# A chunked delta-rule recurrence before two MLPs on one core: two recurrence steps per stage, group 0 spread over more banks, the first MLP's gate partly moved to ScalarE

## The chip, the cores and the metric

The kernel runs on one NeuronCore of a Trainium2 chip. Its engines are TensorE (PE), VectorE (DVE), ScalarE (ACT), GpSimd (POOL) and SyncE (SP), which here only issues DMAs. Each engine works through its own list of instructions in the order in which they are written, and engines wait for each other on semaphores. The metric is the device time of one execution in microseconds; of the kernel before, three runs took 1158.55, 1160.21 and 1163.09 us, median 1160.21.

## The reference

```python
for t in range(S):                                   # B, H, S, D = 4, 8, 768, 48
    kt, vt, bt = (k_n[:, :, t], v[:, :, t], beta[:, :, t, None])      # k_n: k over its norm
    y[:, :, t] = np.einsum('bhd,bhde->bhe', q[:, :, t], state)
    v_old = np.einsum('bhde,bhd->bhe', state, kt)
    state = state + bt[:, :, :, None] * np.einsum('bhd,bhe->bhde', kt, vt - v_old)
# x: y as (3072 tokens, 384)
h = x @ w_in1                                        # 384 -> 2048
g = np.where(h >= 1, h, np.where(h <= -1, 0.0, (h + 1) ** 2 / 4))
x = g @ w_out1                                       # 2048 -> 384
h = x @ w_in2
return (h * np.clip(h + 3.0, 0.0, 6.0) / 6.0) @ w_out2
```

All of it is float32.

## The kernel before

Time is cut into six groups of 128 tokens per batch; a group is the source of one tile of 512 tokens for the MLPs (128 of each of four batches). A group has eight steps: four batches, two chunks of 64 tokens, all eight heads in a step (four pairs of heads, one on partitions 0 to 63, one on 64 to 127). Step t of a batch needs the state that step t - 4 left, so four steps in a row are of different batches.

The recurrence is solved in chunks. For a group, TensorE forms Gram blocks of the keys (`gram`, L266, four a group), ScalarE copies them (`gram_out`, L483), and VectorE inverts 128 x 32 small triangular systems (`inv_step`, L624): four transposes of the copy in (L635), a scaling (L637), 31 times a product and an addition (L645, L649), a last scaling (L639), and four transposes out (`invert_out`, L681). The 64-token inverse is made of two 32-token ones by a coupling in two products (`cross_a`, `cross_b`, L303 and L313), each copied by ScalarE (L498, L504). A step then has `state_product` (L293, with VectorE's subtraction, L717), `masked` (L283, the masked product of keys and queries, L712), `update_product` (L322), `output_and_state` (L335, with VectorE's addition to the state, L726) and `transpose_y` (L351), whose result ScalarE and VectorE write as high and low part of the MLP's input (L523, L735).

The MLPs work in hidden blocks of 128 of the 2048 features: `hidden` (L361) has nine matmuls of 512 columns (three slices of the input by three products of high and low parts), `project` (L377) nine more into three banks `ybank`. Between them stands the gate: ScalarE computes `ua` and `ub` (L537), VectorE `gp`, `gf`, the rounded part `ghi` and the rest `glo` (L743). MLP 1 on tile g - 1 runs in the same loop as the recurrence on group g. For the first tile ScalarE and GpSimd split each weight block into high and low parts (L530, L878); SyncE stores them to DRAM and reads them back for later tiles.

Of eight PSUM banks three are `ybank`, two `hbank`, and P, Q, R belong to the recurrence. In group 0, where no MLP runs, odd steps use two of the `ybank` (`first_banks`, L175). The order of the work is written out by hand: in each step of groups 1 to 5 TensorE does the pieces of the recurrence between hidden and projection pieces (L441 to L479), and VectorE fills the room between its gate's operations with a fixed number of inversion steps of the next group (`shares`, `filler`, L775 to L789).

After the last group a second block of code runs tile 5 of MLP 1 and the six tiles of MLP 2 with four hidden banks.

## Time and profile before

| | |
|---|---|
| Profiled execution | 1161.85 us, of which the span is 1160.1 us |
| Median of three runs | 1160.21 us |
| TensorE busy | 1075.4 us, 93% |
| VectorE busy | 810.0 us, 70% |
| ScalarE busy | 385.5 us, 33% |
| GpSimd busy | 131.4 us, 11% |
| Mean granted clock of TensorE | 0.945 |
| First hidden block starts | at 113.86 us |

The span runs from the first to the last instruction. Busy is the time in which an engine has work in hand; TensorE's matmuls are pipelined, so its busy share is not its share of peak. A record of a float32 matmul appears twice, so eight matmuls of a step's piece are 16 records. A clock of 1.00 is 2.4 GHz, one of 0.50 is 1.2 GHz. Names of tiles are given without buffer numbers.

### The profile page before, as it was taken

How to read it: one execution, taken by the hardware profiler on the slowest of the kernel's cores; microseconds unless marked ns; L12 is line 12 of the kernel's file. 1: busy time of each engine (PE TensorE's matmuls, PEld its weight loads, DVE VectorE, ACT ScalarE, POOL GpSimd, SP SyncE). 2: the span in 40 equal slices, each digit the busy share in tenths (PEclk: the TensorE clock that was granted, in tenths of full speed). 3: DMA queues.
4: the chain of work that ended last, by engine and by line, in shares of the span. 5: the costliest groups of instructions: out<-in, count | busy, mean ns of one | idle time of the engine just before them, and what ended most of it. 6: DMA issues, size and time to landing. Idle time of an engine off the chain costs nothing. (4 is left out here: it accounts for less than half of the span.)

```text
span 1160.1 us, 22232 instructions
## 1 busy us (share of the span) xinstructions
PE 1075.4 (93%) x9424; PEld 857.2 (74%) x9424; DVE 810.0 (70%) x1512; ACT 385.5 (33%) x882; POOL 131.4 (11%) x114
## 2 busy tenths in 40 slices
PE   6069989999999999999989999999999999999998
PEld 5057767677777777777767777788888888888886
DVE  7989799977897788778865549975454444445443
ACT  3033434333333333333333235343333323233322
POOL 1522232210001000100000005320000000000000
PEclk8555999989999999999989999999999999999999
DMA  6015455554455445544545547700000000000000
GB/s 259 0 49 197 167 180 183 180 212 146 149 155 192 142 147 153 189 146 151 156 126 156 154 139 260 242 28 1 28 1 1 28 1 28 1 28 1 28 1 28
DMA packets 43746, 128.51 MB, mean 111 GB/s; under 512 B 5632, under 2 KB 5760, under 8 KB 43648
## 3 DMA queue, kind: packets, MB, share of 16 engines
q1 hardware_dynamic: 43648, 127.09, 33.6%
q8 instruction: 75, 1.23, 0.4%
q14 instruction: 23, 0.19, 0.1%
HBM read 109.77 MB, written 17.30 MB: 110 GB/s over the span
## 5 line engine op out<-in xcount | busy, mean ns | idle before, releaser
L1063 DVE SCALAR_TENSOR_TENSOR gf<-ua,ub 128x512 f32<-128x512 f32 x96 | 66.5, 692 | 196.2 <-ACT ub L1021 196.2
L388 PE MATMUL ybank<-ghi,wpair 128*128 128x512 f32 x240 | 107.3, 447 | 4.8 <-DVE ghi L754 4.8
L372 PE MATMUL hbank<-xhi,wpair 128*128 128x512 f32 x240 | 106.2, 443 | 0.9 <-DVE xlo L740 0.9
L374 PE MATMUL hbank<-xhi,wpair 128*128 128x512 f32 x240 | 97.9, 408 | 0.0
L539 ACT ACTIVATE ua<-hbank 128x512 f32<-128x512 f32 x80 | 47.2, 591 | 150.6 <-PE hbank L374 150.6
L373 PE MATMUL hbank<-xlo,wpair 128*128 128x512 f32 x240 | 97.0, 404 | 0.0
L389 PE MATMUL ybank<-ghi,wpair 128*128 128x512 f32 x240 | 94.6, 394 | 0.0
L1068 DVE TENSOR_TENSOR glo<-gf,ghi 128x512 fp32r<-128x512 f32 x112 | 89.8, 802 | 3.9
L987 PE MATMUL ybank<-ghi,w2hi 128*128 128x512 f32 x216 | 84.1, 389 | 0.0
L988 PE MATMUL ybank<-ghi,w2lo 128*128 128x512 f32 x216 | 84.1, 389 | 0.0
L746 DVE SCALAR_TENSOR_TENSOR gp<-ua 128x512 f32<-128x512 f32 x80 | 58.9, 736 | 34.0 <-ACT ub L540 33.6
L394 PE MATMUL ybank<-glo,wpair 128*128 128x512 f32 x240 | 80.6, 393 | 0.2
L1020 ACT ACTIVATE ua<-hbank 128x512 f32<-128x512 f32 x48 | 28.7, 598 | 142.2 <-PE hbank L974 142.2
L732 DVE TENSOR_TENSOR Sst<-Sst,R 48x192 f32<-48x192 f32 x88 | 30.8, 350 | 59.7 <-PE R L347 58.9
L875 POOL TENSOR_TENSOR vn<-kc,nnat 128x192 f32<-128x192 f32 x48 | 29.9, 624 | 347.4 <-PEq L281 315.3
L649 DVE TENSOR_TENSOR Tb<-Tb,prod 128x31 f32<-128x31 f32 (+15 forms) x155 | 61.6, 397 | 3.0
L992 PE MATMUL ybank<-glo,w2hi 128*128 128x512 f32 x216 | 60.7, 389 | 0.0
L645 DVE TENSOR_TENSOR prod<-Nb,Tb 128x31 f32<-128x31 f32 (+15 forms) x155 | 58.0, 374 | 3.0
L750 DVE TENSOR_TENSOR gf<-gp,ub 128x512 f32<-128x512 f32 x80 | 57.9, 724 | 1.6
L388 PEld LDWEIGHTS ybank<-ghi,wpair 128*128 128x128 f32 x240 | 44.8, 187 | 16.3 <-DVE ghi L754 5.6
L757 DVE TENSOR_TENSOR glo<-gf,ghi 128x512 fp32r<-128x512 f32 x80 | 55.3, 691 | 1.7
L372 PEld LDWEIGHTS hbank<-xhi,wpair 128*128 128x128 f32 x240 | 46.8, 195 | 12.9 <-issue 1.1
(182 smaller groups left out, 2460.1 us busy)
## 6 DMA issues: line engine op xcount, KB each, us to landing
wpair<-wsplit SPq DMA_DIRECT2D x160, 384.0 KB, 3.1
kc<-chain_in SPq DMA_DIRECT2D x48, 448.0 KB, 4.0
wraw<-w_mlp SPq DMA_DIRECT2D x32, 384.0 KB, 4.6
wsplit<-wpair SPq DMA_DIRECT2D x16, 768.0 KB, 4.1
kblk<-k_block SPq DMA_DIRECT2D x6, 768.0 KB, 7.0
out_t<-x SPq DMA_DIRECT2D x6, 768.0 KB, 3.3
kg<-gram_in SPq DMA_DIRECT2D x16, 256.0 KB, 4.7
x<-gram_in SPq DMA_DIRECT2D x2, 768.0 KB, 6.2
```

Of the source, the lines that this page charges most:

```text
L372: e.matmul(hbank[F % 2][:, :], wh[:, 0, c], xhi[x][:, k, :], start=k == 0, stop=False)
L373: e.matmul(hbank[F % 2][:, :], wh[:, 0, c], xlo[x][:, k, :], start=False, stop=False)
L374: m = e.matmul(hbank[F % 2][:, :], wl[:, 0, c], xhi[x][:, k, :], start=False, stop=k == KC - 1)
L388: e.matmul(ybank[k][:, :], wh[:, 1, c], ghi[F % 2][:, :], start=f == 0, stop=False)
L389: e.matmul(ybank[k][:, :], wl[:, 1, c], ghi[F % 2][:, :], start=False, stop=False)
L394: m = e.matmul(ybank[k][:, :], wh[:, 1, c], glo[F % 2][:, :], start=False, stop=f == NF - 1)
L649: m = e.tensor_tensor(tb[:, lo:HC, 0:w], tb[:, lo:HC, 0:w], pr, ALU.add)
L987: e.matmul(ybank[k][:, :], wh[:, 1, c], ghi[f % 4][:, :], start=f == 0, stop=False)
L988: e.matmul(ybank[k][:, :], wl[:, 1, c], ghi[f % 4][:, :], start=False, stop=False)
L992: mm = e.matmul(ybank[k][:, :], wh[:, 1, c], glo[f % 4][:, :], start=False, stop=f == NF - 1)
L1063: e.scalar_tensor_tensor(gi[:, :], ua[i][:, :], 6.0, ub[i][:, :], ALU.min, ALU.mult)\
L1068: e.tensor_tensor(glo[i][:, :], gi[:, :], ghi[i][:, :].bitcast(fp32), ALU.subtract).then_inc(glo_sb, 1)
```

## The change

Pairs. Two consecutive steps (2q and 2q + 1, of different batches) go together as pair q: each piece of the recurrence is issued for both, each copy or elementwise operation takes both in one instruction. P and R become one tensor `PR` of two banks, one for each step of the pair, and the coupling uses its last 128 columns; Q takes the mask product, the update, the state increment and the transposes in turn. Chain rows `kc` are loaded by pairs into two buffers (before: by steps into four).

Order. The MLP's work is numbered in units (`unit`): hidden and projection blocks in turn. `place` says after how many units each piece of a pair stands; all engines follow it. In tile 0, 12 units (`LEAD`) go first without a step, then each pair has five units; later each pair has eight. Gram blocks are formed two groups ahead (before: one), so that group 2's are formed in group 0.

Group 0. Pairs of odd q use the MLP's bank pair `HB` and `ybank2`, so that two pairs (four steps) go side by side. Its coupling is done for all four pairs at once: one product into `HB`, one copy, one product into `PR`, one copy.

Inversion. ScalarE writes the Gram blocks in the form in which one transpose brings them in (six activations a block instead of one). The four transposes out are steps of the inversion; the first of them, of the part that `cross_a` reads, signals by itself. `fill_share` gives out the steps by a cost and a due phase, at most four or five units of cost at once.

Gate of MLP 1. ScalarE computes relu(0.5 - 0.5 h), relu(1 - that) and its square, each in place, waiting for the one before; VectorE takes the maximum with h, then the rounded part and the rest. `gp` and one VectorE operation go. The same gate stands in the last block of code for tile 5.

```diff
+        def unit(i):
+
+
+            tile, r = divmod(i, 2 * NF)
+            if r == 0 or r % 2:
+                if r < 2 * NF - 1:
+                    return "h", NF * tile + (r + 1) // 2
+                return "p", NF * tile + NF - 1
+            return "p", NF * tile + r // 2 - 1
+
+        def place(g, j):
+
+
+            first = 2 * NF * (g - 1)
+            if g == 1:
+                b = first + LEAD + 5 * j
+                return b, b, b + 1, b + 2, b + 3, b + 4
+            if j == 0:
+                return first - 1, first + 1, first + 2, first + 4, first + 5, first + 7
+            b = first + 8 * j
+            return b, b, b + 1, b + 3, b + 4, b + 6
...
+        def rooms(q):
+
+            return (HB, ybank[2]) if second(q) else (PR, Q)
...
+            def load_chain(q):
+                if q >= 2:
+                    e.wait_ge(sd_mm, q - 1)
+                e.dma_start(kc[:, 2 * (q % 2):2 * (q % 2) + 2, :],
+                            chain_in[2 * q * 128:(2 * q + 2) * 128, :].rearrange("(s p) c -> p s c", p=128))\
...
+            load_chain(2)
+            load_chain(3)
+            load_gram(2 * GB + 4)
+            load_gram(2 * GB + 5)
+            load_chain(4)
+            load_chain(5)
+            units_to(LEAD)
...
-
-            for s in range(SL):
-                if s >= B:
-                    state_product(s, first_banks(s)[0])
-                elif s >= 2:
-                    e.wait_ge(s_sb, s - 1)
-                cross_a(s, first_banks(s)[1])
-                if s:
-                    output_and_state(s - 1, x1_mt[:, NP * (s - 1):NP * s, :], *first_banks(s - 1))
...
-                cross_b(s, first_banks(s)[1])
-                if s:
-                    transpose_y(s - 1)
-                update_product(s, first_banks(s)[1])
...
+            first_cross_a()
+            e.wait_ge(mt_raw, GQ)
+            first_cross_b()
+            for q in range(0, GQ, 2):
+                for r in (q, q + 1):
+                    update_product(r)
+                for j in (q, q + 1):
+                    gram_to(2 * GB + j, ybank[j % 2])
+                for r in (q, q + 1):
+                    output_and_state(r)
+                if q + 2 < GQ:
+                    for r in (q + 2, q + 3):
+                        state_product(r)
+                for r in (q, q + 1):
+                    transpose_y(r)
+            e.wait_ge(gram_sb, 3 * GB)
+            units_to(LEAD - 2)
+            cross_a(GQ, True)
+            units_to(LEAD)
+            cross_b(GQ)
...
-                for s in range(SL):
-                    t = SL * g + s
-                    if s == 0:
-                        hidden(tile, 0)
-                        if ahead:
-                            gram_q(GB * (g + 1))
-                    state_product(t, P)
...
-                        chain_rows(t + 1)
-                        masked(t + 1, kc[(t + 1) % KCR])
-                    if s:
-                        hidden(tile, 2 * s)
-                    cross_a(t, R)
-                    if s == 0:
-                        hidden(tile, 1)
-                    else:
-                        project(tile, 2 * s - 1, FULL[:2])
...
-                    cross_b(t, R)
...
-                    else:
-                        project(tile, 2 * s - 1, FULL[2:])
-                        transpose_y(t - 1)
-                    update_product(t, R)
-                    if s == 0:
-                        project(tile, 0, FULL[:2])
-                    else:
-                        hidden(tile, 2 * s + 1)
-                    output_and_state(t, MT[t % 2], P, R)
-                    if s:
-                        project(tile, 2 * s, FULL[:2])
...
-                    project(tile, 2 * s, FULL[2:])
...
+                for j in range(GQ):
+                    q = GQ * g + j
+                    s0, kq, gr, up, st, tr = place(g, j)
+                    units_to(s0)
+                    state_product(q)
+                    units_to(kq)
+                    masked(q, Q, rows_of(q))
+                    units_to(gr)
+                    if g + 2 < NG:
+                        gram_to(GB * (g + 2) + j, Q)
+                    units_to(up)
+                    update_product(q)
+                    if q + 1 < NQ:
+                        cross_a(q + 1, False)
+                    units_to(st)
+                    output_and_state(q)
+                    if q + 1 < NQ:
+                        cross_b(q + 1)
+                    units_to(tr)
+                    transpose_y(q)
+            units_to(2 * NF * (NG - 1))
...
-                j = n % GB
...
+                if n % GB == 0:
+                    e.wait_ge(nb_in, g)
+                u = slice(2 * NP * (n % GB), 2 * NP * (n % GB + 1))
+                blocks = src[:, :].rearrange("p (u c) -> p u c", c=C)
+                for quad in range(4):
+                    a, c = HC * quad, HC * (quad % 2)
+                    e.activation(KD[a:a + HC, u, :], blocks[a:a + HC, :, c:c + HC], ACT.Copy)
+                for a in (HC, C + HC):
+                    m = e.activation(KO[g % 3][a:a + HC, u, :], blocks[a:a + HC, :, 0:HC], ACT.Copy)
+                m.then_inc(gram_sb, 1)
...
-                e.activation(ua[F % 2][:, :], hbank[F % 2][:, :], ACT.Relu, scale=0.5, bias=0.5)
-                e.activation(ub[F % 2][:, :], hbank[F % 2][:, :], ACT.Relu, scale=0.5, bias=-0.5).then_inc(u12_sb, 1)
+                u = ua[F % 2][:, :]
+                then(e.activation(u, hbank[F % 2][:, :], ACT.Relu, scale=-0.5, bias=0.5))
+                then(e.activation(u, u, ACT.Relu, scale=-1.0, bias=1.0))
+                e.activation(u, u, ACT.Square).then_inc(u_in, 1)
...
+                if n == 1:
+                    e.wait_ge(nb_in, g + 1)
+                    e.wait_ge(gam_rdy, g + 1)
                     e.wait_ge(tb_zero, g + 1)
...
+                elif n >= INV:
+                    if n == INV:
+                        e.transpose(xh[:, :, HC:C].rearrange("p u i -> p i u"), tij).then_inc(xh_rdy, 1)
+                    elif n == INV + 1:
+                        if g:
+                            e.wait_ge(x12_mm, GQ * g)
+                        e.transpose(TH[:, :, :].rearrange("p u j -> p j u"), tji).then_inc(th_rdy, 1)
+                    elif n == INV + 2:
+                        e.transpose(xh[0:32, :, 0:HC].rearrange("p u i -> p i u"), tij[0:32])
+                    else:
+                        e.transpose(xh[64:96, :, 0:HC].rearrange("p u i -> p i u"), tij[64:96]).then_inc(xt_rdy, 1)
+                    return
...
+            def fill_share(g, share, most=1000):
+
+                end = inv_at[2] + most
+                while inv_at[0] == g and g < NG and inv_at[2] < min(share * INV_COST, end):
+                    inv_step(g, inv_at[1])
+                    inv_at[2] += inv_cost(inv_at[1])
+                    inv_at[1] += 1
+                    if inv_at[1] == STEPS:
+                        inv_at[0], inv_at[1], inv_at[2] = g + 1, 0, 0
+
+            def finish(g):
+                fill_share(g, 2.0)
+
+            def fill_at(phase):
+
+
+                for g in range(2, NG):
+                    a, b = max(GQ * g - 4.6, GQ), GQ * g - 0.9
+                    fill_share(g, min((phase - a) / (b - a), 2.0), 4)
+
+            def phase_of(i):
+                tile, r = divmod(i, 2 * NF)
+                return GQ + (r - LEAD) / 5 if tile == 0 else GQ * (tile + 1) + r / 8
...
             def gate(F, fill):
+
                 i = F % 2
-                e.wait_ge(u12_sb, F + 1)
-                signal(e.scalar_tensor_tensor(gp[:, :], ua[i][:, :], 1.0, ua[i][:, :], ALU.min, ALU.mult))
-                at = own[0]
-                fill()
-                e.wait_ge(dve_own, at)
-                signal(e.tensor_tensor(gf[i][:, :], gp[:, :], ub[i][:, :], ALU.add))
-                at = own[0]
-                fill()
-                e.wait_ge(dve_own, at)
+                e.wait_ge(u_in, F + 1)
+                e.tensor_tensor(gf[i][:, :], ua[i][:, :], hbank[i][:, :], ALU.max).then_inc(gf_sb, 1)
+                fill(0.0)
+                e.wait_ge(gf_sb, F + 1)
                 e.tensor_copy(ghi[i][:, :], gf[i][:, :]).then_inc(ghi_sb, 1)
-                fill()
+                fill(0.5)
                 e.wait_ge(ghi_sb, F + 1)
                 e.tensor_tensor(glo[i][:, :], gf[i][:, :], ghi[i][:, :].bitcast(fp32), ALU.subtract)\
                     .then_inc(glo_sb, 1)
-                fill()
-
-            then(e.memset(XH[:, :, :], 0.0))
+                fill(1.0)
...
+            for q in range(0, GQ, 2):
+                at0 = (0.30, 0.56)[q // 2]
+                for r in (0, 1):
+                    if q:
+                        fill_share(1, 0.47 + 0.05 * r)
+                        state_product(q + r)
+                for r in (0, 1):
+                    fill_share(1, at0 + 0.05 * r)
+                    state(q + r)
+                for r in (0, 1):
+                    fill_share(1, at0 + 0.10 + 0.03 * r)
+                    transposed(q + r)
...
+                ahead = g + 2 < NG
+                for j in range(GQ):
+                    q = GQ * g + j
+                    s0, kq, gr, up, st, tr = place(g, j)
+                    units_to(s0 - 1)
+                    state_product(q)
+                    if j == 0:
+                        fill_share(g + 1, 0.01)
+                    units_to(kq - 1)
+                    masked(q)
+                    fill_at(phase_of(kq))
+                    if ahead and j == 2:
+                        norm(g + 2)
+                    units_to(up - 1)
+                    if ahead and j < 2:
+                        norm_half(g + 2, j)
+                        if j == 1:
+                            norm_root(g + 2)
+                    if j == GQ - 1:
+                        finish(g + 1)
+                    units_to(st - 1)
+                    state(q)
+                    fill_at(phase_of(st))
+                    units_to(tr - 1)
+                    transposed(q)
+                    fill_at(phase_of(tr))
```

TensorE in group 0, before: from the update product of step 1 to the output of step 3. `Us` are the updates, `XH` the inverse, `KK` the Gram copy, `Yt` the output to be transposed.

```order
L331 MATMUL ybank<-vn,XH 64x48 x8
L309 MATMUL R<-XH,KK 32x32 x8
L342 MATMUL ybank<-Us,x 64x48 x8
L347 MATMUL ybank<-Us,kc 48x48 x8
L318 MATMUL R<-Fs,TH 32x32 x8
L355 MATMUL Q<-ident,Yt 128x128
L356 MATMUL Q<-ident,Yt 64x64
L357 MATMUL Q<-ident,Yt 64x64
L331 MATMUL R<-vn,XH 64x48 x8
L309 MATMUL ybank<-XH,KK 32x32 x8
L342 MATMUL P<-Us,x 64x48 x8
```

Each update follows the transposes of the step before it, and each coupling stands in two halves around an output.

The same engine and place now: the common coupling (x64 each), two pairs' updates, two Gram blocks of group 2, two pairs' outputs and states. `HB`, `PR` and `ybank` are banks, `x` is scratch in the buffer of the later results.

```order
L380 MATMUL HB<-XH,KO 32x32 x64
L392 MATMUL PR<-x,TH 32x32 x64
L439 MATMUL Q<-vn,XH 64x48 x16
L439 MATMUL ybank<-x,XH 64x48 x16
L331 MATMUL ybank<-kg 64x64 x32
L458 MATMUL PR<-Us,x 64x48 x16
L466 MATMUL Q<-Us,kc 48x48 x16
L458 MATMUL HB<-x 64x48 x16
L466 MATMUL ybank<-x,kc 48x48 x16
L351 MATMUL PR<-Sst,kc 128x96 x8
```

The coupling of a step stood between other steps' pieces; it now stands ahead of all.

TensorE in a late tile, before: the last part of a hidden block, then a piece of coupling and an update, part of a projection, output and state, the start of the rest of the projection.

```order
L374 MATMUL hbank<-xhi,wpair 128x512
L318 MATMUL R<-Fs,TH 32x32 x8
L331 MATMUL R<-Rs,XH 64x48 x8
L388 MATMUL ybank<-ghi,wpair 128x512
L389 MATMUL ybank<-ghi,wpair 128x512
L388 MATMUL ybank<-ghi,wpair 128x512
L389 MATMUL ybank<-ghi,wpair 128x512
L394 MATMUL ybank<-glo,wpair 128x512 x2
L342 MATMUL P<-Us,MT 64x48 x8
L347 MATMUL R<-Us,kc 48x48 x8
L388 MATMUL ybank<-ghi,wpair 128x512
L389 MATMUL ybank<-ghi,wpair 128x512
```

The projection is cut in two around the small matmuls.

TensorE in a late tile now: update and first coupling of a pair, a whole projection, then output, state and second coupling.

```order
L439 MATMUL Q<-Rs,XH 64x48 x16
L407 MATMUL PR<-XH,KO 32x32 x16
L511 MATMUL ybank<-ghi,wpair 128x512
L512 MATMUL ybank<-ghi,wpair 128x512
L511 MATMUL ybank<-ghi,wpair 128x512
L512 MATMUL ybank<-ghi,wpair 128x512
L511 MATMUL ybank<-ghi,wpair 128x512
L512 MATMUL ybank<-ghi,wpair 128x512
L516 MATMUL ybank<-glo,wpair 128x512 x3
L458 MATMUL PR<-Us,MT 64x48 x16
L466 MATMUL Q<-Us,kc 48x48 x16
L420 MATMUL PR<-Fs,TH 32x32 x16
```

Each x16 is two steps' work where x8 was one's, and projections are no longer cut in two.

VectorE in a late tile, before: a gate with inversion steps (L645, L649) between its four operations, then the low part of a step.

```order
L746 SCALAR_TENSOR_TENSOR gp<-ua 128x512
L645 TENSOR_TENSOR prod<-Nb,Tb 128x231
L649 TENSOR_TENSOR Tb<-Tb,prod 128x11x21
L750 TENSOR_TENSOR gf<-gp,ub 128x512
L645 TENSOR_TENSOR prod<-Nb,Tb 128x220
L754 CAST ghi<-gf 128x512
L649 TENSOR_TENSOR Tb<-Tb,prod 128x10x22
L645 TENSOR_TENSOR prod<-Nb,Tb 128x207
L757 TENSOR_TENSOR glo<-gf,ghi 128x512
L649 TENSOR_TENSOR Tb<-Tb,prod 128x9x23
L645 TENSOR_TENSOR prod<-Nb,Tb 128x192
L740 TENSOR_TENSOR xlo<-Q,xhi 128x3x64
```

Seven inversion steps stand inside and behind this one gate.

VectorE now: a gate, the pair's subtraction and mask, and inversion steps (L825, L829) between them.

```order
L950 TENSOR_TENSOR gf<-ua,HB 128x512
L953 CAST ghi<-gf 128x512
L829 TENSOR_TENSOR Tb<-Tb,prod 128x7x25
L956 TENSOR_TENSOR glo<-gf,ghi 128x512
L825 TENSOR_TENSOR prod<-Nb,Tb 128x156
L829 TENSOR_TENSOR Tb<-Tb,prod 128x6x26
L923 TENSOR_TENSOR Rs<-vn,PR 64x384 x2
L913 TENSOR_TENSOR MT<-Q,mask 128x512
L825 TENSOR_TENSOR prod<-Nb,Tb 128x135
L829 TENSOR_TENSOR Tb<-Tb,prod 128x5x27
L825 TENSOR_TENSOR prod<-Nb,Tb 128x112
L829 TENSOR_TENSOR Tb<-Tb,prod 128x4x28
```

The gate has three operations, `Rs` and `MT` are written for both steps at once, and one inversion step, not three, stands before the gate's last operation.

## Rows read from the trace of the kernel before

**Rows 1.** Windows by stretch: length, busy time of five engines (instructions), clock, DMA share, GB/s.

```profile
57.50:113.86 56.36, 42.64 (x728) 36.50 (x729) 48.89 (x113) 20.53 (x67) 12.75 (x13) 0.50 0.34 111
113.86:237.16 123.30, 115.80 (x1288) 86.76 (x1289) 111.61 (x196) 47.49 (x115) 33.82 (x25) 0.96 0.53 182
237.16:353.52 116.36, 112.26 (x1290) 86.71 (x1288) 96.02 (x196) 38.60 (x104) 9.01 (x12) 0.97 0.52 164
353.52:582.25 228.73, 221.40 (x2577) 170.66 (x2576) 190.57 (x391) 77.21 (x208) 17.63 (x25) 0.99 0.51 160
582.25:692.95 110.70, 106.05 (x1145) 81.20 (x1144) 64.01 (x115) 36.49 (x100) 3.85 (x7) 0.97 0.48 143
692.95:1160.10 467.15, 458.69 (x2016) 377.85 (x2016) 247.93 (x358) 155.08 (x270) 33.31 (x16) 1.00 0.13 45
```

**Rows 2.** Window of the last stretch, TensorE alone.

```profile
800.00:900.00 100.00, 100.00 (x443) 1.00 0.02 8
```

**Rows 3.** TensorE in order of time, one step of group 3: start, us, line, tiles.

```profile
413.19 1.03 PE L298 MATMUL P<-Sst,kc 112*128 112x96 f32 x8
414.15 0.68 PE L288 MATMUL Q<-kc 48*64 48x64 f32 x16
414.76 0.50 PE L372 MATMUL hbank<-xhi,wpair 128*128 128x512 f32 x1
...
417.04 0.44 PE L309 MATMUL R<-XH,KK 32*32 32x32 f32 x16
417.41 0.50 PE L388 MATMUL ybank<-ghi,wpair 128*128 128x512 f32 x1
...
420.17 0.27 PE L355 MATMUL Q<-ident,Yt 128*128 128x128 f32 x1
...
420.98 0.50 PE L372 MATMUL hbank<-xhi,wpair 128*128 128x512 f32 x1
...
423.26 0.49 PE L342 MATMUL P<-Us,MT 64*64 64x48 f32 x10
...
424.03 0.50 PE L388 MATMUL ybank<-ghi,wpair 128*128 128x512 f32 x1
...
426.21 0.47 PE L298 MATMUL P<-Sst,kc 112*128 112x96 f32 x3
```

**Rows 4.** TensorE in order of time, a Gram block in group 3's stage.

```profile
375.85 1.15 PE L270 MATMUL Q<-kg 48*64 48x64 f32 x32
376.93 0.44 PE L318 MATMUL R<-Fs,TH 32*32 32x32 f32 x16
```

**Rows 5.** Waits of TensorE, tiles 1 to 4: total, times, longest.

```profile
PE R L309 <- DVE XH L688: 7.8, 3, 3.4
```

**Rows 6.** Costliest groups on the page: busy, mean ns, idle before.

```profile
L388 PE MATMUL ybank<-ghi,wpair 128*128 128x512 f32 x240 | 107.3, 447 | 4.8 <-DVE ghi L754 4.8
...
L539 ACT ACTIVATE ua<-hbank 128x512 f32<-128x512 f32 x80 | 47.2, 591 | 150.6 <-PE hbank L374 150.6
...
L746 DVE SCALAR_TENSOR_TENSOR gp<-ua 128x512 f32<-128x512 f32 x80 | 58.9, 736 | 34.0 <-ACT ub L540 33.6
```

**Rows 7.** VectorE in order of time, ends of the first inversion.

```profile
14.98 7.84 DVE L635 STREAM_TRANSPOSE Nb<-KK 32x1024 f32<-32x1024 f32 x4
...
55.50 1.90 DVE L688 STREAM_TRANSPOSE XH<-Tb 128x1024 f32<-128x1024 f32 x1
```

**Rows 8.** TensorE in order of time, group 0 and the first Gram of tile 0.

```profile
89.64 1.09 PE L331 MATMUL R<-Rs,XH 64*64 64x48 f32 x16 [0.37 <-ACT XH L508]
...
95.84 0.45 PE L331 MATMUL ybank<-Rs,XH 64*64 64x48 f32 x4
...
117.97 1.98 PE L270 MATMUL Q<-kg 48*64 48x64 f32 x32
```

**Rows 9.** DMA issues on the page: KB each, us to landing.

```profile
kc<-chain_in SPq DMA_DIRECT2D x48, 448.0 KB, 4.0
```

**Rows 10.** Groups by form, the last stretch's first gate operation.

```profile
L1058 DVE SCALAR_TENSOR_TENSOR gp<-ua 128x512 f32<-128x512 f32 x16 | 17.6, 1099 | 7.8 <-ACT ub L1018 7.8
```

938 lines of the change are left out of this document (504 added, 434 removed).

## The prediction, as put on record before the changed kernel ran

> **What bounds the kernel now.** I read the page first (TensorE 93% busy, VectorE 70%), then the windows by stretch, then TensorE's order of time in one group, then VectorE's inversion. [rows 1] cuts the span where each tile of MLP 1 starts on TensorE. Four kinds of stretch are seen: 113.86 us before the first tile, with a clock of 0.50 (1.2 GHz) over group 0; tile 0 in 123.30; tiles 1 to 4 in 455.79 (116.36 + 228.73 + 110.70); the rest in 467.15, where only the MLPs are left. From 113.86 on TensorE is the bound. The last stretch is almost pure: 2016 matmuls of 512 columns, 100 us of them holding 443 records [rows 2], so 0.2257 us each. A tile has 288 of them, 65.0 us. What a tile of 114.4 us has above that is the recurrence, and [rows 3] shows one step of it: 13.02 us from one state product (413.19) to the next (426.21). Its small matmuls take, start to start, 0.96 (state product) + 0.61 (mask product) + 0.37 (coupling) + 0.37 (the second coupling, taken as the first) + 0.81 (transposes and update) + 0.77 (output and state) = 3.89 us. The other 9.13 us hold 36 big matmuls, which at 0.2257 are 8.13. So five places where small work is put between big work cost 1.00 us beyond both, 0.20 each. Eight steps are 104.2, four Gram blocks at 1.08 start to start [rows 4] are 4.3, and the remaining 5.9 of a 114.4 us tile is waiting, the longest for VectorE's last transpose of the inverse [rows 5].
>
> **The stages of tiles 1 to 4.** A pair of steps issues the same matmuls as two steps, but in five places (four without a Gram block) where ten stood. Big: 72 x 0.2257 = 16.25. Places: 5 x 0.20 = 1.00, or 0.80 with four. Small: 2 x 3.89 = 7.78 less what is saved when two small groups stand as one. That is not shown before; bounds: nothing, and 0.14 a group, because 32 records of the Gram take 1.08 start to start [rows 4] and 16 of the nearly equal mask product 0.61 [rows 3]. With six groups that is 0 to 0.84; I take 0.5, the middle and a bit, as 16 of the coupling cost only 0.37. A pair is then 16.25 + 1.00 + 7.28 + 1.08 = 25.6 us with a Gram block, 24.3 without, against 27.1 and 26.0. The Grams move one tile ahead (those of group 2 into group 0), so tiles 1 and 2 have them and tiles 3 and 4 do not: 2 x 102.4 + 2 x 97.3 = 399.4. Waiting: the inverse is now due a quarter of a tile before the group, and its first transposed piece alone releases the coupling, so the 7.8 us of [rows 5] go. What is late next is the first gate of a tile: only one hidden block (2.03), the mask product and, in two tiles, a Gram stand between it and its projection, and VectorE does state product, mask and a portion first. I take 2.5 us a tile (bounds 0 and the 5.9 of before), so 409.4 against 455.8: 46.4 less.
>
> **VectorE and ScalarE beside it.** The gate loses one of four VectorE operations (0.736 us) and gains one on ScalarE (0.591, [rows 6]), and its three there now wait for each other. From a finished hidden block to the rounded gate it is 3 x 0.59 + at most 2 x 0.74 = 3.25 us, about what it was (0.59 more, 0.74 less). The cover is a projection and a hidden block, 18 x 0.2257 = 4.06 us, plus small work; before it failed seven times in 80, 4.8 us in all [rows 6]. The maximum reads PSUM; I price it as the add it replaces. The inversion loses three of four input transposes of 1.96 us [rows 7]. VectorE was busy 190.57 of 228.73 us in tiles 2 and 3 [rows 1]; it loses 16 x 0.74 + 5.9 = 17.7 a tile, so about 78 of 100.
>
> **Group 0.** The inversion ran from 14.98 to 57.40 [rows 7]. One input transpose replaces four (7.84 to 1.96), but ScalarE now cuts each Gram block with six activations instead of one; bounds 0 and 5.9 gained, I take 1.8, nearer to nothing, since eighteen small activations stand on that way where three stood. The first coupling then waits for the first piece of the result, not the fourth: 57.4 - 3 x 1.9 - 1.8 = 49.9 instead of 57.4, the other three pieces beside it. From there TensorE is at half clock, as before (nothing in 57.50 to 113.86 raised it). A step with state product takes 6.20 us (89.64 to 95.84, [rows 8]), 1.92 of it the product (twice the 0.96 of [rows 3]), and a Gram block 1.98. Work: 8 x 4.28 + 4 x 1.92 + 4 Grams x 1.9 (new in this stretch) = 49.5, less 1.5 by merging. Waits that I add by following the order: (i) ScalarE in the common coupling, two copies of 1024 columns and four of 512, at 0.59 for 512, 4.9 with gaps. (ii) VectorE, whose portions of group 1's inversion stand before the pairs' operations; one portion is (42.4 less 18 of whole operations) / 62 = 0.4. Between the transposes of the first half and the updates of the second stand a copy 0.6, a low part 0.6, four portions 1.6, a subtraction 1.1, and for the second pair 1.8 more: 5.7. (iii) At the end a copy, two low parts and three portions, 3.0. (iv) The chain rows now come in two buffers of a pair: the load for pair 2 is issued only when pair 0's output and state increment are done, 2.5 us before TensorE wants it, and a load of half that size took 4.0 to land [rows 9]; I take 5.6 for it, 3.1 of waiting (bounds 0 and 8). Sum 64.7, so the first tile starts at 114.6: 0.7 us more. Side by side, the steps lose most of their dependence, but the Grams, the half clock and this load eat it; bounds for the stretch 8 less and 6 more.
>
> **Tile 0.** Twelve units without steps: 12 x 9 x 0.2257 = 24.4; the first hidden block at half clock and a part of the second 2.6; the first gate's wait 1.0; group 1's first coupling 1.8 with its places: 29.8. Then 20 units (blocks of nine matmuls) with four pairs: 180 x 0.2257 = 40.6, 20 places 4.0, small 29.1, Grams 4.3: 78.0. Here VectorE is short. The inversion of group 2 (42.4 - 5.9 = 36.5) is to be done within 3.1 of the four pairs, 61 us, beside eight gates (3 x 0.74 each, 17.7) and the rest of VectorE's work: of its 111.61 busy us before, the inversion and 16 gates of 2.9 leave 22, three quarters of that 16, by merging 13. Together 67 in 61. I add 6 us of waits (bounds 0 and 15, what the stretch had above its work: 123.30 - 104.2 - 4.3): 113.8 against 123.3, 9.5 less. Splitting the weights now has 4.1 us a block in the lead where a step gave 6.5, and SyncE's queue has chain loads 4 and 5 waiting ahead of the weights' stores and loads; two blocks are split by then, so I add nothing and leave up to 8 us to the range.
>
> **The rest.** Unchanged but for tile 5's gate. Its first operation takes 1.099 us there [rows 10] against 0.736 in the stages before, and this stretch has 12 us above 2016 x 0.2257. I take 2 us off (bounds 0 and 4). The page SBUF — State Buffer of the Trainium skill (section 🔬 SBUF: two separate sides) says that a VectorE operation with two SBUF inputs and a GpSimd operation exclude each other for a whole instruction; the maximum has one input in PSUM, and by the rule alone this would be 4 rather than 2.
>
> **Sum.** 1160.1 - 46.4 + 0.7 - 9.5 - 2 = 1102.9 us of span. The profiled run was 1161.85, 1.75 around its span, and the median of three runs 1160.21, 1.64 under it: 1103.0.
>
> A page speaks against part of it: TensorEngine Tiling (Array Packing) of the Trainium skill, section Key Properties, says that changing the tiling mode drains TensorE, which [rows 3] agree with. Counting changes of tile shape instead of places, a pair would have 12 where 20 stood, because 64-row updates now stand right before 32-row couplings. At half of 0.20 each the saving is 0.8 a pair instead of 1.0, 20 x 0.2 = 4 us more, 1107 in all.
>
> **Rivals.**
> (a) VectorE or the serial gate eats the places' gain: waits stay near the 6 us a tile of before in tiles 1 to 4 and 12 in tile 0. For it: pairs lump VectorE's work, transposes of 2 us stand inside gates. Against: over 20 us a tile free. 1103 + 4 x 3.5 + 6 = 1123, up to 1133 if the merging saves nothing either (20 x 0.5). 0.18.
> (b) Everything is covered and merging saves 0.84: 20 x 0.34 = 6.8 and 10 us of waits less, 1086. 0.12.
> (c) The places are not what costs: the 0.20 is paid by small groups wherever they stand. Then only waits, Grams (8.6 us moved) and starts are gained: 1103 + 20 x 1.5 = 1133. Against: the excess stands at all five places alike. 0.07.
> (d) Slower: the gate misses its cover. Place: each of the 80 blocks of tiles 0 to 4, projection waiting for the rounded gate. It decides from a mean wait of 0.72 us a block (80 x 0.72 = 57), that is from a latency of 4.8 us where no small work stands between, and of 6 and more where it does. The portion inside the gate (up to 1.6 us) and the three serial activations are for it, with 3.25 + 1.6 = 4.85; against it, places give every second block 1 to 4 us more. At 0.9 us a block: 1175. 0.04.
> (e) The forecast, 1090 to 1116: 0.59.
>
> Half a per cent (6 us) is about what can be told from no change. Only (d) and a bad (c) end near or above 1154: faster 0.93, same 0.03, slower 0.04. The range, 1085 to 1130, leaves out most of (c), (d) and a part of (a).
>
> **What would show it.** Right: tile starts 97 to 103 us apart from tile 1 on; pairs of 25.6 and 24.3; four or five small runs each; first hidden block near 114, and the state product of the second half waiting for its load; no wait of the first coupling on the inverse's transposes. Wrong: waits for the rounded gate in most blocks (d); pairs above 26 without waits (c); a first hidden block before 106, a higher clock in group 0; VectorE never idle and TensorE waiting at the coupling of group 2 for over 8 us (a).

## The result, and the profile after

The changed kernel took 1133.43 us (median of four runs, 1132.95 to 1135.02) against 1161.65 of the kernel before beside it: a ratio of 0.9763, 95% interval 0.9737 to 0.9788. It is 2.4% faster, and 30 us slower than the 1103.0 forecast. The profiled run is 1133.73 us with a span of 1131.9. On its page TensorE is busy 92% (93% before), VectorE 61% (70%).

The windows of the changed kernel, cut where the first hidden block of each tile of MLP 1 starts on TensorE, as [rows 1] cut the kernel before (length, busy time and instructions of the five engines, clock, DMA share, GB/s). Tile 0 stands whole in the second row and in two parts, ahead of the first step's state product and from it on, in the third and fourth; the last row begins with tile 5:

```profile
0.00:113.83 113.83, 55.92 (x1225) 52.53 (x1225) 87.98 (x231) 45.37 (x104) 28.13 (x21) 0.66 0.36 125
113.83:256.35 142.52, 120.44 (x1368) 94.81 (x1369) 111.78 (x178) 63.57 (x124) 39.69 (x27) 0.93 0.57 188
113.83:155.31 41.48, 31.62 (x172) 22.98 (x173) 30.41 (x39) 17.07 (x30) 15.49 (x10) 0.91 0.59 206
155.31:256.35 101.04, 88.83 (x1196) 71.83 (x1197) 81.37 (x139) 46.50 (x95) 24.20 (x18) 0.93 0.56 180
256.35:361.57 105.22, 104.89 (x1289) 85.76 (x1288) 77.72 (x153) 53.39 (x108) 8.20 (x9) 1.00 0.59 175
361.57:466.57 105.00, 104.87 (x1289) 85.75 (x1288) 77.20 (x152) 53.39 (x108) 7.64 (x9) 1.00 0.56 162
466.57:568.39 101.82, 100.14 (x1161) 81.87 (x1160) 69.06 (x138) 44.37 (x83) 3.34 (x5) 1.00 0.55 161
568.39:668.86 100.47, 97.16 (x1081) 78.75 (x1080) 41.17 (x70) 43.15 (x80) 1.95 (x3) 1.00 0.52 146
668.86:1131.90 463.04, 457.79 (x2016) 378.11 (x2016) 231.22 (x342) 167.20 (x286) 32.28 (x16) 1.00 0.13 45
```

| stretch | before [rows 1] | forecast | after | after less forecast |
|---|---|---|---|---|
| to the first tile | 113.86 | 114.6 | 113.83 | -0.8 |
| tile 0 | 123.30 | 113.8 | 142.52 | +28.7 |
| tiles 1 to 4 | 455.79 | 409.4 | 412.51 | +3.1 |
| tile 5 and the rest | 467.15 | 465.15 | 463.04 | -2.1 |

The miss is one stretch. Tile 0 was to lose 9.5 us and gained 19.2. In tile 1 TensorE is busy 104.89 of 105.22 us at clock 1.00; in tile 0 it is idle for 22 us, and busy for 120.44 us, at a clock of 0.93, with work that differs from tile 1's by 79 records of small matmuls. The waits of TensorE in the changed kernel (total, times, longest), first of tile 0 ahead of the steps, which the text calls the lead, then of tile 0 from the first step on. Two of them end where a window begins: the 4.0 us for `xlo` lie just before tile 0, and the 0.9 us for `XH` at the end of the lead.

```profile
PE ybank L516 <- DVE glo L956: 4.8, 3, 2.1
PE ybank L511 <- DVE ghi L953: 4.1, 3, 1.5
PE HB L496 <- DVE xlo L943: 4.0, 1, 4.0
...
PE Q L477 <- DVE Sst L935: 5.6, 2, 3.5
PE Q L439 <- ACT KO L616: 3.1, 4, 1.7
PE Q L364 <- DVE xlo L943: 2.3, 1, 2.3
PE Q L331 <- DVE MT L913: 1.2, 2, 0.9
PE PR L351 <- ACT XH L655: 0.9, 1, 0.9
```

Most name VectorE, which is busy only 111.78 of 142.52 us, as long as in the tile 0 of before (111.61 of 123.30). So against the kernel before its sum did not grow, though it has fewer operations, and its results come later.

### The profile page after: what moved, and what is told of

Read it like the earlier page. It is cut to its first block and busy times, and to the rows that moved or that the text cites. A ratio compares the mean times of both kernels' runs of the same rounds, so it can differ in the third digit from the quotient of the medians.

```text
span 1131.9 us, 21799 instructions
## 1 busy us (share of the span) xinstructions
PE 1041.2 (92%) x9424; PEld 857.6 (76%) x9424; DVE 696.1 (61%) x1263; ACT 470.4 (42%) x892; POOL 121.2 (11%) x86
## 5 line engine op out<-in xcount | busy, mean ns | idle before, releaser
L511 PE MATMUL ybank<-ghi,wpair 128*128 128x512 f32 x240 | 102.2, 426 | 7.7 <-DVE ghi L953 6.0
L496 PE MATMUL HB<-xhi,wpair 128*128 128x512 f32 x240 | 99.2, 413 | 4.0 <-DVE xlo L943 4.0
L950 DVE TENSOR_TENSOR gf<-ua,HB 128x512 f32<-128x512 f32 x80 | 54.7, 683 | 76.6 <-ACT ua L692 75.9
L512 PE MATMUL ybank<-ghi,wpair 128*128 128x512 f32 x240 | 96.0, 400 | 0.0
L690 ACT ACTIVATE ua<-HB 128x512 f32<-128x512 f32 x80 | 47.7, 596 | 116.1 <-PE HB L498 115.7
L1285 DVE TENSOR_TENSOR glo<-gf,ghi 128x512 fp32r<-128x512 f32 x112 | 93.0, 831 | 3.9
L497 PE MATMUL HB<-xlo,wpair 128*128 128x512 f32 x240 | 95.1, 396 | 0.0
L498 PE MATMUL HB<-xhi,wpair 128*128 128x512 f32 x240 | 95.0, 396 | 0.0
L1240 ACT ACTIVATE ua<-HB 128x512 f32<-128x512 f32 x48 | 28.7, 598 | 141.4 <-PE HB L1192 141.4
L516 PE MATMUL ybank<-glo,wpair 128*128 128x512 f32 x240 | 70.0, 401 | 4.8 <-DVE glo L956 4.8
L829 DVE TENSOR_TENSOR Tb<-Tb,prod 128x31 f32<-128x31 f32 (+15 forms) x155 | 64.7, 418 | 3.7
L825 DVE TENSOR_TENSOR prod<-Nb,Tb 128x31 f32<-128x31 f32 (+15 forms) x155 | 60.8, 392 | 3.4
L956 DVE TENSOR_TENSOR glo<-gf,ghi 128x512 fp32r<-128x512 f32 x80 | 58.0, 725 | 1.7
L1084 POOL TENSOR_TENSOR vn<-kc,nnat 128x384 f32<-128x384 f32 x22 | 18.9, 860 | 370.6 <-DVE Rs L923 341.6
L516 PEld LDWEIGHTS ybank<-glo,wpair 128*128 128x128 f32 x240 | 46.1, 193 | 16.3 <-DVE glo L956 6.1
L496 PEld LDWEIGHTS HB<-xhi,wpair 128*128 128x128 f32 x240 | 45.8, 191 | 14.7 <-issue 4.1
L498 PEld LDWEIGHTS HB<-xhi,wpair 128*128 128x128 f32 x240 | 45.8, 191 | 10.1
```

The costliest lines, as they stand in the source:

```text
L496: e.matmul(hbank[F % 2][:, :], wh[:, 0, c], xhi[x][:, k, :], start=k == 0, stop=False)
L497: e.matmul(hbank[F % 2][:, :], wh[:, 0, c], xlo[x][:, k, :], start=False, stop=False)
L498: m = e.matmul(hbank[F % 2][:, :], wl[:, 0, c], xhi[x][:, k, :], start=False, stop=k == KC - 1)
L511: e.matmul(ybank[k][:, :], wh[:, 1, c], ghi[F % 2][:, :], start=f == 0, stop=False)
L512: e.matmul(ybank[k][:, :], wl[:, 1, c], ghi[F % 2][:, :], start=False, stop=False)
L516: m = e.matmul(ybank[k][:, :], wh[:, 1, c], glo[F % 2][:, :], start=False, stop=f == NF - 1)
```

## Experiments

Every kernel ran beside the kernel before on one chip. In the table "tile 0" is read from the profiled run. The kernel before had a median of 1158.7 to 1161.7 us from one experiment to the next, so a ratio decides where it can, and a difference of under 3 us between two experiments settles nothing. Nor does one of under 3 us in tile 0 of a single profile: run e11 changed nothing in tile 0 and had 139.71 there. A portion is the few inversion steps that VectorE does at a time between other work.

| run | edit | us | ratio, 95% interval | tile 0 |
|---|---|---|---|---|
| (changed) | | 1133.4 | 0.9763 [0.9737, 0.9788] | 142.52 |
| e1 | square root for group 2 ten units later | 1131.4 | 0.9761 [0.9736, 0.9787] | 138.83 |
| e2 | low parts of weights left out | 1117.9 | 0.9644 [0.9620, 0.9669] | 129.07 |
| e3 | inversion of group 2 thin | 1126.3 | 0.9716 [0.9689, 0.9743] | 132.17 |
| e4 | no portions inside a gate | 1148.4 | 0.9903 [0.9873, 0.9934] | 147.26 |
| e5 | weights' subtraction in quarters | 1127.1 | 0.9708 [0.9668, 0.9747] | 137.85 |
| e6 | e1, e2 and e3 | 1111.4 | 0.9577 [0.9544, 0.9609] | 120.29 |
| e7 | pairs from unit 8, six units each | 1129.7 | 0.9734 [0.9702, 0.9766] | 138.18 |
| e8 | fewer ScalarE copies of Gram blocks | 1136.1 | 0.9789 [0.9756, 0.9822] | 142.13 |
| e9 | e1, e5 and e7 | 1120.9 | 0.9647 [0.9615, 0.9679] | 128.04 |
| e10 | VectorE does the weights' subtraction | 1130.4 | 0.9726 [0.9691, 0.9760] | 137.65 |
| e11 | one place more a pair, tiles 1 to 4 | 1142.6 | 0.9833 [0.9798, 0.9867] | 139.71 |
| e12 | the old gate | 1157.8 | 0.9972 [0.9952, 0.9993] | 145.88 |
| b1 | before, low parts left out | 1152.0 | 0.9927 [0.9899, 0.9954] | 113.40 |
| b2 | before, with the new gate | 1163.2 | 1.0025 [1.0006, 1.0043] | 117.91 |
| e13 | e9, no portion before the rounded gate | 1129.4 | 0.9738 [0.9716, 0.9761] | 135.78 |
| e14 | e1, e7 and e10 | 1122.6 | 0.9676 [0.9652, 0.9701] | 129.85 |
| e15 | e9, low parts of outputs first | 1120.9 | 0.9659 [0.9631, 0.9687] | 130.28 |
| e16 | e9 with eighths | 1119.0 | 0.9640 [0.9613, 0.9668] | 128.18 |

### GpSimd holds VectorE up

Theory C says that GpSimd's subtractions for the weights hold VectorE's operations up. VectorE and GpSimd of the changed kernel in order of time (start, us), at the second pair of tile 0:

```profile
179.84 0.69 DVE L950 TENSOR_TENSOR gf<-ua,HB 128x512 f32<-128x512 f32 x1
180.56 0.43 DVE L953 CAST ghi<-gf 128x512 fp32r<-128x512 f32 x1
180.61 2.04 POOL L1088 TENSOR_TENSOR wpair<-wraw,wpair 128x768 fp32r<-128x768 f32 x1 [7.34 <-ACT wpair L684]
180.90 1.93 DVE L825 TENSOR_TENSOR prod<-Nb,Tb 128x156 f32<-128x156 f32 x1
182.87 0.32 DVE L829 TENSOR_TENSOR Tb<-Tb,prod 128x156 f32<-128x156 f32 x1
```

The portion at 180.90 takes 1.93 us and ends 0.18 after GpSimd's subtraction; the operation of the same size right behind it takes 0.32. If the two engines shared a rate evenly, 0.32 us of work could not become 1.93. Run e2 leaves the low parts out:

```
-  e.tensor_tensor(wlo[L % RING], pieces(wraw[L % 2][:, :]), whi[L % RING].bitcast(fp32), ALU.subtract)
+  the same on columns 0:8 of each half; wlo set to zero once, ahead of the first
```

> Left out: GpSimd forms the low parts of MLP 1's weights in 8 of 384 columns only, the rest is zero. Copies, stores, loads and all matmuls stay. Theory C (GpSimd's subtractions of 1.8 to 2.1 us stretch VectorE's operations with two SBUF inputs in tile 0, seen as 1.8 to 2.2 us instead of 0.3 to 0.7): tile 0 falls by 8 to 15 us from 142.5, and such operations are back at 0.3 to 0.7 us; kernel 1119 to 1126. Theory B alone (too much VectorE work of its own): tile 0 falls by less than 4 us. Tiles 1 to 5 have no such subtraction and stay.

Measured: 1117.9 us, a little beyond theory C's range, and tile 0 13.5 us shorter. That the weights themselves come late is no rival, as none of TensorE's waits above names them. VectorE's groups over tile 0 (busy us, mean ns, idle before), of the changed kernel:

```profile
L829 DVE TENSOR_TENSOR Tb<-Tb,prod 128x87 f32<-128x87 f32 (+15 forms) x34 | 18.6, 546 | 1.0
L825 DVE TENSOR_TENSOR prod<-Nb,Tb 128x31 f32<-128x31 f32 (+15 forms) x34 | 16.6, 487 | 0.5
L956 DVE TENSOR_TENSOR glo<-gf,ghi 128x512 fp32r<-128x512 f32 x16 | 13.8, 865 | 0.3
L950 DVE TENSOR_TENSOR gf<-ua,HB 128x512 f32<-128x512 f32 x16 | 11.0, 684 | 20.0 <-ACT ua L692 19.8
L953 DVE CAST ghi<-gf 128x512 fp32r<-128x512 f32 x16 | 10.1, 630 | 0.3
```

and of e2, the same groups:

```profile
L829 DVE TENSOR_TENSOR Tb<-Tb,prod 128x87 f32<-128x87 f32 (+15 forms) x34 | 12.4, 366 | 1.0
L825 DVE TENSOR_TENSOR prod<-Nb,Tb 128x31 f32<-128x31 f32 (+15 forms) x34 | 11.8, 348 | 0.5
L956 DVE TENSOR_TENSOR glo<-gf,ghi 128x512 fp32r<-128x512 f32 x16 | 11.0, 686 | 0.3
L950 DVE TENSOR_TENSOR gf<-ua,HB 128x512 f32<-128x512 f32 x16 | 10.9, 680 | 18.3 <-ACT ua L692 18.1
L953 DVE CAST ghi<-gf 128x512 fp32r<-128x512 f32 x16 | 8.4, 524 | 0.3
```

Four groups were held up, by 15.5 us together (6.2 + 4.8 + 2.8 + 1.7). The fifth, the maximum that reads a hidden block in PSUM, was not (684 and 680 ns). Does VectorE wait out a whole instruction of GpSimd, or do the two share a rate? Runs e5 and e16 cut the subtraction:

```
+  for c in range(0, DM, DM // 4):        (e16: DM // 8)
+      s = slice(c, c + DM // 4)
+      m = e.tensor_tensor(wlo[L % RING][:, :, s], ..., whi[L % RING][:, :, s].bitcast(fp32), ALU.subtract)
```

> GpSimd forms the low part of each weight block of MLP 1 in four subtractions of 192 columns instead of one of 768. Nothing is left out. Theory C1 (a VectorE operation with SBUF inputs alone waits out GpSimd's whole instruction): a wait is then at most some 0.5 us, such operations fall from 0.49 to 0.87 us back toward 0.35 to 0.7, tile 0 falls by 5 to 12 us, kernel 1121 to 1128. Theory C2 (the two share a port's rate for as long as both run): the sum of the excess stays, kernel 1131 to 1136.

Measured: 1127.1 us, in C1's range, and tile 0 4.7 us shorter, just under it. The four groups took 53.9 us, 10.3 more than in e2 where they had taken 15.5 more, and the longest `glo` took 1.11 us instead of 2.22. So a third of the excess went: more than C2 allows, less than C1 hoped. VectorE gets in between two quarters, but meets more of them. Its groups over tile 0, of the changed kernel and then of e5:

```profile
L1088 POOL TENSOR_TENSOR wpair<-wraw,wpair 128x768 fp32r<-128x768 f32 x14 | 27.6, 1973 | 79.9 <-ACT wpair L684 79.9
```

```profile
L1090 POOL TENSOR_TENSOR wpair<-wraw,wpair 128x192 fp32r<-128x192 f32 x58 | 40.5, 729 | 64.9 <-ACT wpair L684 64.9
```

A quarter of 1973 ns is 493; the shortest quarter takes 583 and the mean 729, so a part is the price of a smaller instruction, and for the rest GpSimd is held up too. It has the time. The page SBUF — State Buffer of the Trainium skill (section Who interferes with whom) counts copies and casts, when their operands meet the conditions of a two-port mode, among what can contend, as well as two SBUF inputs; by that rule, the cast's 630 against 524 ns agrees.

e10 moves the subtraction to VectorE itself:

```
 gate(F, fill)                          # VectorE
+if F + 2 < NF: wait for whi_sb, F + 3; wlo[(F + 2) % RING] = wraw[F % 2] - whi[(F + 2) % RING]
```

> VectorE itself does the low parts of 14 of MLP 1's 16 weight blocks, behind the gate of each block; GpSimd keeps the first two. Nothing is left out. At some 0.95 us each (0.69 us are measured for 512 columns) that is 13.3 us more of VectorE in tile 0, against 15.5 us that it lost by GpSimd's subtractions beside it. Theory C (GpSimd's 2 us instructions hold up VectorE's operations): the busy time is even, no operation is held up for 2 us at a bad moment, tile 0 falls by 2 to 8 us, kernel 1125 to 1131. Rival (what counts is VectorE's busy sum, and a wait for the weights' copy now stands in its queue): 1133 to 1142.

Measured: 1130.4 us: its 14 subtractions of 949 ns are 13.3 us more, and the held-up groups are back at 385, 338 and 687 ns, so VectorE's sum is about even; theory C holds at its weak end by tile 0 (4.9 us shorter), while the intervals of the two ratios overlap.

b1 makes e2's edit in the kernel before:

> The kernel before with one edit: GpSimd forms the low parts of MLP 1's weights in 8 of 384 columns only (the rest, left out, is zero). In the changed kernel this edit gave 15.5 us. If the hold-up by GpSimd cost the kernel before as much, it is no part of why tile 0 grew: tile 0 of before then falls from 123.3 to about 110, the kernel to 1143 to 1149. If the change made tile 0 more sensitive to it (VectorE was 91% busy there before and TensorE still 94%), tile 0 falls by 3 to 7 us, the kernel to 1153 to 1157, and 8 to 12 us of the growth are this.

Measured: 1152.0 us, 0.7% less, with tile 0 at 113.40 instead of 123.30. Both lie between the two expectations: 9.9 us of the old tile 0 were this hold-up. The changed kernel paid 13.5. So some 4 us of the growth come from it (3.6 by tile 0; the ratios fell by 0.0119 there and 0.0073 here, a difference of 5 us), close to what these runs can tell from nothing. But nearly all of it was missing in the forecast, which built tile 0 from undisturbed work and 7 us of waits.

### VectorE's own work

e3 leaves out most of group 2's inversion, which VectorE does in tile 0:

```
+                elif g == 2:          # e3, in a step of the inversion
+                    if n % 4 == 0: one multiplication of one column
+                    else: return
```

> Left out: the inversion of group 2, which VectorE does beside the four pairs of tile 0, is 16 operations of one column instead of 63 whole ones (some 22 us of VectorE's time less); its transposes and all waits stay. Theory B (VectorE's work on the inverse stands ahead of what the steps and gates need): the stretch of the four pairs falls from 102.1 to 86 to 92 us, kernel 1117 to 1123, while the stretch before the first step stays at 40.5. Theory D (the pairs of tile 0 wait for ScalarE's six copies of each Gram block and for weights): the pairs fall by less than 4 us.

Measured: 1126.3 us, 3 us above theory B's range. In the profile B got what it expected, and D did not: the steps' part of tile 0 took 91.2 us instead of 101.0, the lead stayed (41.0). TensorE's clock in that part was 1.00 instead of 0.93.

The reason for e1 is this pair of rows of ScalarE in the changed kernel: it stood 8.10 us ahead of the square root, while the third hidden block waited for its gate.

```profile
131.23 0.23 ACT L621 ACTIVATE n<-ss 128x32 f32<-128x32 f32 x1 [8.10 <-DVE ss L898]
131.37 0.58 ACT L690 ACTIVATE ua<-HB 128x512 f32<-128x512 f32 x1
```

```
-units_to(3); norm(2); units_to(LEAD - 2); cross_a(GQ)        # ScalarE; VectorE likewise
+units_to(LEAD - 2); cross_a(GQ); norm(2)
```

> The square root of group 2's key norms, and VectorE's work on them, are moved from the third and fourth hidden block of tile 0 to behind the first coupling of group 1 (ten units later); nothing is left out. Theory A (a queue blocked at its head): in the changed kernel ScalarE stood 8.1 us before this square root while the gate of the third hidden block waited, and TensorE with it; the stretch before the first step (40.5 us) then falls by 4 to 8 us, the kernel to 1126 to 1130. Theory B (VectorE has too much work there, whatever the order): the stretch stays within 2 us, the kernel at 1132 to 1134.

Measured: the same ratio (0.9761), and the lead 39.3 us instead of 41.5 (40.5 in the expectation, which cut it elsewhere). Theory A falls as a cause of its own. ScalarE no longer stands there, and TensorE's waits for the rounded gate fall from 4.1 us to 2.0, but those for its low part are 5.1 instead of 4.8: VectorE was the next in line.

> The three edits that each made it faster, together: low parts of MLP 1's weights in 8 columns only, the inversion of group 2 as 16 operations of one column (both left out as before), and the square root for group 2 ten units later. Alone they gave 15.5, 7.1 and 2.0 us of 1133.4. If they are separate causes the sum is 24.6 and the kernel 1107 to 1111, with tile 0 near 118; if they fill the same VectorE queue, and the later ones find it already relieved, 1111 to 1117. If tile 0 ends near 113.8, nothing else is missing from the forecast's working of it; what is above that has another cause (weights, ScalarE, the granted clock).

Measured: 1111.4 us. Windows of e6, tile 0 whole and in its two parts:

```profile
112.32:232.61 120.29, 112.05 (x1368) 89.86 (x1369) 80.14 (x131) 64.08 (x124) 16.79 (x27) 0.99 0.65 221
112.32:144.74 32.42, 28.83 (x173) 22.04 (x173) 24.91 (x39) 17.21 (x30) 6.52 (x11) 0.95 0.73 255
144.74:232.61 87.87, 83.22 (x1196) 67.82 (x1197) 55.22 (x92) 46.87 (x95) 10.27 (x16) 1.00 0.62 208
```

Of the 28.7 us above the forecast 22.2 are gone. In tile 0 the three gave 27.5 one by one (13.5, 10.3, 3.7). By the ratios they gave 0.0168 one by one and 0.0186 together, so whether they overlap or add up is not settled. Of the 22.2, 13.8 are idle time of TensorE (22.1 less 8.2) and 8.4 are busy time (120.4 less 112.0). The second part is the granted clock. In the changed kernel four stretches of tile 0, behind its first 3.8 us, lie on the lower level, 1.2 GHz, 17.1 us together; in the 4 us ahead of each TensorE was busy for 1.58 to 2.05. In e6 only the first 3.0 us are on that level. Half of the 17.4 us that TensorE was busy there beyond e6 is 8.7, near the 8.4. One of the four, with TensorE busy 1.91 of 4.00 us, and then 4.00 of 4.00 at a clock of 0.50:

```profile
172.00:176.00 4.00, 1.91 (x9) 1.23 (x7) 3.85 (x8) 1.14 (x4) 1.27 (x1) 0.96 0.87 283
...
176.00:180.00 4.00, 4.00 (x16) 2.90 (x16) 2.43 (x9) 2.44 (x5) 0.00 (x0) 0.50 1.02 421
```

e8 leaves out four of ScalarE's six copies of each Gram block of group 3:

```
-for quad in range(4): KD[...] = blocks[...]        # ScalarE's gram_out
+for quad in range(4 if g < 3 else 0): KD[...] = blocks[...]
```

> Left out: the four of six copies by which ScalarE takes the diagonal parts of group 3's Gram blocks in tile 0 (group 3's inversion then works on old values). Theory D (ScalarE's six copies a block delay the gates and updates of tile 0): tile 0 falls by 4 to 8 us, kernel 1125 to 1130. Rival (VectorE is late there anyway): tile 0 falls by under 2 us, kernel 1131 to 1134.

Measured: no gain (0.9789, tile 0 at 142.13). TensorE's waits that name ScalarE's copies fall from 3.1 us to 0.3, and those for VectorE's state (`Sst`) and low part (`xlo`) rise from 7.9 to 10.4: theory D falls.

### Where the portions and the pairs stand

> VectorE does no portion of an inversion between the three operations of a gate; all stand behind the third one, up to twelve units of cost instead of four (five) at a time. Nothing is left out. Theory E (portions, the 2 us transposes above all, delay the rounded gate inside it): the waits for the rounded gate and its low part in tile 0 go (together some 10 us of the stretch before the first step), kernel 1123 to 1128. Rival (the total of VectorE's work counts, and a longer run of portions behind the gate delays the next operation as much): within 3 us of 1133, with waits moved to the state and subtraction operations.

```
                 e.tensor_tensor(gf[i][:, :], ua[i][:, :], hbank[i][:, :], ALU.max)...
-                fill(0.0)
                 ...
-                fill(0.5)
```

(and `fill`'s limits 4 and 5 become 12). Measured: 1148.4 us, 15 us more and far outside both expectations. In the lead the waits for the rounded gate grew from 4.1 to 7.6 us: up to twelve units of portions in one run make the next gate late. Only 4.7 us of the 15 are in tile 0; tiles 1 to 3 took 9.0 more. Small portions inside the gates were not the fault. The edit moves the portions and makes them larger at once, so which of the two costs is not shown.

e13 takes `fill(0.0)` out of e9's gate and sets the limits to 6:

> The three fixes together (1120.9 us) and, in every gate, no portion between the maximum and the rounded copy; the other two places take up to 6 units of cost instead of 4 (5). Nothing is left out. The rounded gate is what TensorE waits for first, the low part only six matmuls later: if a portion in that place is what makes it late, the waits for it in tile 0 (4.9 us there) fall and the kernel reaches 1115 to 1119. Rival, by the run without portions inside the gate, which was 15 us slower: bunched portions cost more than they free, 1122 to 1130.

Measured: 1129.4 us, 8 more than e9. The same again, with only one of three places closed: the rival is right.

> The four pairs of tile 0 begin after 8 units instead of 12 and take six units each instead of five; group 1's inverse is due four units earlier. Nothing is left out. Theory F (twelve units are not needed as a lead, and the crowding of five units a pair is what makes VectorE late): the four pairs stall less, kernel 1122 to 1130. Rival G (VectorE's work of the lead is what is short, so a shorter lead only moves the wait to group 1's coupling): 1131 to 1140.

```
-LEAD = 12          place(1, j): b = first + LEAD + 5 * j; b, b, b + 1, b + 2, b + 3, b + 4
+LEAD = 8           place(1, j): b = first + LEAD + 6 * j; b, b, b + 1, b + 3, b + 4, b + 5
```

Measured: 1129.7 us, tile 0 138.2. Theory F, weakly: it just reaches its range, tile 0 is 4.3 us shorter, and its ratio's interval overlaps that of the changed kernel.

> Three edits that leave nothing out, together: the low parts of MLP 1's weights in four subtractions each, the square root for group 2 behind the first coupling, the pairs of tile 0 from unit 8 at six units each. Alone they gave 6.4, 2.0 and 3.7 us of 1133.4. Separate causes: 1120 to 1123. One shared cause (VectorE's queue with GpSimd on its inputs), of which each takes the same part: 1124 to 1128.

Measured: 1120.9 us, 0.9647. The three add up (2.0 + 6.4 + 3.7 = 12.1; measured 12.5), so this is better than both kernels with nothing left out.

> VectorE does the low parts of MLP 1's weights (as in the run above), with the square root for group 2 later and the pairs of tile 0 from unit 8 at six units each. Nothing is left out. Sum of the separate gains: 3.1 + 2.0 + 3.7 = 8.8 us, 1124 to 1126. If the longer lead was what hid VectorE's 13 us more: 1127 to 1132.

Measured: 1122.6 us, 1.4 under the range expected, which these runs do not settle.

```
 for r in (0, 1):                       # e15, VectorE in group 0
-    fill_share(1, at0 + 0.10 + 0.03 * r)
+    if q == 0: fill_share(1, at0 + 0.10 + 0.03 * r)
     transposed(q + r)
```

> The three fixes (1120.9 us) and, in group 0's last pair, VectorE forms the low parts of the transposed outputs ahead of its portions of group 1's inversion. Nothing is left out. TensorE waits there for the first hidden block (2.8 to 4.0 us, on the low parts). If the portions are what it waits for: first hidden block 1 to 3 us earlier and the kernel 1118 to 1120. Rival: the portions come back in VectorE's queue of the lead, kernel 1120 to 1123.

> The three fixes with GpSimd's subtractions cut in eight (96 columns each) instead of four. Nothing is left out. Theory C1 (a VectorE operation waits out one instruction of GpSimd): waits are halved once more, 1 to 3 us of tile 0, kernel 1118 to 1120. Rival: in quarters the four took 2.9 us a block against 1.97 in one piece, in eighths they take over 4, and the weights' low parts come late or hold VectorE as often: 1121 to 1128.

Measured: 1120.9 for e15, where the first hidden block came 2.2 us earlier than in e9 (110.91 against 113.11) and tile 0 took 2.2 us more (130.28 against 128.04), as the rival had it: the portions came back in the lead (32.3 us for 30.2). And 1119.0 for e16, in the range of C1, though 1.9 us from e9 is less than these runs settle. e16 has the lowest median with nothing left out, 0.964 of the kernel before, where e9 has 0.965.

### The gate and the places

> The gate of MLP 1 as in the kernel before (ScalarE two operations, VectorE four, portions in the same places), in all tiles; everything else as changed. Nothing is left out. Forecast's price: in tile 5 and after the new gate gives 2 us (measured: that stretch fell by 4.1), so 2 to 4 us come back there. In tile 0 VectorE has 16 operations more, all with SBUF inputs alone, that GpSimd holds up too: theory B and C make tile 0 12 to 18 us longer, kernel 1148 to 1156; if the serial gate was what cost tile 0, it gets shorter by 3 to 8 us, kernel 1127 to 1133.

e12 puts back ScalarE's two operations and VectorE's four, in all tiles. Measured: 1157.8 us, slower than either side expected, and not where theories B and C put it: tile 0 grew by 3.4 us and not 12 to 18. Windows of e12, tile 0, tiles 1 to 3, and the stretch from tile 5 on:

```profile
115.97:261.85 145.88, 120.41 (x1369) 95.34 (x1369) 122.17 (x193) 51.94 (x108) 40.25 (x27) 0.93 0.53 179
261.85:373.13 111.28, 107.61 (x1289) 86.67 (x1288) 89.78 (x170) 41.19 (x92) 7.94 (x9) 0.98 0.56 171
373.13:481.73 108.60, 106.07 (x1289) 85.62 (x1288) 87.64 (x168) 41.20 (x92) 7.47 (x9) 1.00 0.53 156
481.73:588.34 106.61, 102.24 (x1161) 82.89 (x1160) 79.86 (x154) 32.02 (x67) 3.52 (x5) 0.98 0.52 154
689.18:1157.50 468.32, 460.34 (x2016) 378.92 (x2016) 248.02 (x358) 155.32 (x270) 32.92 (x16) 0.99 0.13 45
```

Against the changed kernel tiles 1 to 3 are 14.4 us longer, 8.4 of it idle time of TensorE, and the last stretch 5.3. The serial gate is not what cost tile 0.

> The kernel before with the new gate alone (three operations of ScalarE, three of VectorE, its portions in the same number). Nothing is left out. Going back to the old gate cost the changed kernel 24.4 us. Theory H (the gate alone is most of the gain, since VectorE loses an operation a block and reads PSUM): the kernel before falls by 12 to 24 us, to 1136 to 1148. Theory I (the gate matters only where pairs lump VectorE's work between gates): it falls by the 4 to 5 us of the last stretch and under 6 us more, to 1150 to 1156.

Measured: 1163.2 us, ratio 1.0025: no gain at all, and neither theory. The last stretch fell by 4.0 us (463.16), as in the changed kernel; tile 0 fell by 5.4, and tiles 1 to 4 took 464.0 us instead of 455.8. There ScalarE's third operation delays the copy of the coupling: TensorE waits for it six times in tile 3 (3.0 us), where before it is not among the waits of tiles 1 to 4:

```profile
PE R L319 <- ACT Fs L502: 3.0, 6, 0.5
```

The gate and the rest of the change belong together:

| ratio | old gate | new gate |
|---|---|---|
| the kernel before otherwise | 1 | 1.0025 |
| pairs and all the rest of the change | 0.9972 | 0.9763 |

Neither alone gives more than 0.3%; together they give 2.4%. In neither run was the order of the portions fitted anew to the other gate, and that might give some of it back.

```
-return b, b, b + 1, b + 3, b + 4, b + 6        # place(g, j), for g > 1 and j > 0
+return b, b + 1, b + 2, b + 3, b + 4, b + 6
```

> In tiles 1 to 4 the mask product of pairs 1 to 3 stands one unit later, apart from the state product, and the Gram block one unit behind it: one more place of small work a pair, three a tile, nothing else changed and nothing left out. By the forecast's 0.20 us a place each of tiles 1 to 4 grows by 0.6 us (105.2, 105.0, 101.8, 100.5 before), the kernel by 2.4. Rival (c) of the forecast (small groups pay their cost wherever they stand): the tiles stay within 0.1 us.

Measured: 1142.6 us. Tiles 1 and 2 grew by 3.7 and 4.0 us, tile 3 shrank by 0.6, and tile 4 grew by 0.2. In tiles 1 and 2 the Gram block now stands behind a mask product whose bank has not been read out (waits of TensorE in tile 1: 1.9 us for MT, 1.4 for KO): that is a wait, not a place. Tiles 3 and 4 have no Gram block, and there the price of a place can be read alone: by the forecast each would have grown by 0.6. TensorE in order of time (start, us), a pair from its state product (L351) over the mask product (L364) to the update (L439); the changed kernel:

```profile
516.05 1.92 PE L351 MATMUL PR<-Sst,kc 112*128 112x96 f32 x16
517.90 1.15 PE L364 MATMUL Q<-kc 48*64 48x64 f32 x32
```

its update starts at 525.34; and e11:

```profile
522.54 1.92 PE L351 MATMUL PR<-Sst,kc 112*128 112x96 f32 x16
...
524.24 0.47 PE L511 MATMUL ybank<-ghi,wpair 128*128 128x512 f32 x1
...
526.50 1.15 PE L364 MATMUL Q<-kc 48*64 48x64 f32 x32
527.58 0.50 PE L496 MATMUL HB<-xhi,wpair 128*128 128x512 f32 x1
...
531.88 0.32 PE L439 MATMUL Q<-Rs,XH 64*64 64x48 f32 x4
```

9.29 and 9.34 us for the same matmuls. The big blocks do pay 0.20 more for the place, but the state product takes 1.70 us start to start when big work follows, and 1.85 when the mask product does. Putting small groups side by side gave back most of what the saved place brought: of 0.20 us, 0.05 are left. So in this place the cost belongs to the group of small matmuls more than to the place, which is what rival (c) said.

## Why the prediction missed

**What bounds the kernel: held.** From 113.83 on TensorE is the bound in tiles 1 to 4, and more so than before.

**Tiles 1 to 4: 43.3 us less, forecast 46.4.** Two terms were off and cancel in part. Pairs take 26.2 us with a Gram block and 24.9 without (386.17, 412.35 and 438.56 are state products of one tile; 491.17 and 516.05 of another), forecast 25.6 and 24.3: the 0.5 us for merging was nothing, as the rows above show, and 0.6 us on 16 pairs are 9.6. The waits of 2.5 us a tile, 10.0 in all, were 5.5: TensorE is idle for 0.3, 0.1, 1.7 and 3.3 us in the four tiles. The gain of a pair is there: its small groups take 7.8 us, so with a Gram block 72 big matmuls have 1.1 us above their 16.25 where two single steps had 2.0. But I put it down to places alone, and a pair has half as many small groups as well as half the places; by e11 a place by itself was worth 0.05 us and not 0.20, and no run separates the two for a whole pair. What I did not see either is that the gain hangs on the gate; I priced the gate for VectorE's sum and for tile 5 alone.

**Group 0: 113.83, forecast 114.6, by terms that were off both ways.** VectorE, TensorE and the wait for the chain rows, in order of time:

```profile
19.91 1.96 DVE L796 STREAM_TRANSPOSE Nb<-KD 128x1024 f32<-128x1024 f32 x1 [5.04 <-ACT KO L616]
43.05 2.13 DVE L856 TENSOR_TENSOR Tb<-Tb,prod 128x92 f32<-128x92 f32 x2
51.50 1.91 DVE L810 STREAM_TRANSPOSE XH<-Tb 128x1024 f32<-128x1024 f32 x1
53.55 2.68 PE L380 MATMUL HB<-XH,KO 32*32 32x32 f32 x93 [26.54 <-DVE XH L810]
79.31 3.04 PE L351 MATMUL PR<-Sst,kc 112*128 112x96 f32 x16 [3.92 <-DMA kc<-chain_in]
```

The one transpose ends at 21.87, where the four of [rows 7] ended at 22.82: the six copies a block took back 4.9 of the 5.9 us. Between the two scalings the same operations then took 28.3 us where the kernel before had 25.7, because GpSimd held up seven of them (0.88 to 1.34 us each): the pair of operations at 43.05 takes 2.13 us and took 0.43 before. So the first piece started at 51.50, where the first transpose out of the kernel before started at 49.8 (55.50 less three of 1.90), and the coupling at 53.55 instead of my 49.9. The coupling did wait for the first piece alone, and the wait for chain rows was 3.92 us for 3.1. From the coupling to the first tile it then took 60.3 us where my sum had 64.7, so the rest of the sum was too large by about what the late start cost. That the stretch came out right is luck.

**Tile 0: 142.52, forecast 113.8. This is the step that failed,** in both its parts.
- The lead (41.5 us for 29.8): I counted TensorE's work and 1.0 us of waiting, and nothing of VectorE. But the last three tenths of group 1's inversion, its four transposes of 2 us and the norms of group 2 stand there, and a gate has only a projection and a hidden block, 4.06 us, to hide in, with no small work between. That is the mechanism of rival (d), in the one place where no step stands. What made it fail there was mostly what came on top of VectorE's own work: the lead took 36.8 us without GpSimd's subtractions (e2), 39.3 with the square root later (e1), and 32.4 with both (e6), where group 1's portions and transposes still stood in it. Against my 29.8 that leaves 2.6 us for VectorE's own work in the lead.
- The steps (101.0 for 78.0 + 6): I worked out VectorE's 67 us of work for 61 us of time, and then added 6 us from the range of 0 to 15. The kernel before had 14.8 there, and b1 shows what 9.9 of it were: GpSimd's subtractions. I had named that rule for tile 5 and not for tile 0, where GpSimd is busy for 33.82 of 123.30 us [rows 1]. With GpSimd's subtractions and most of group 2's inversion left out, the steps took 87.9.
- Of the excess in both parts, 8.4 us were TensorE's lower clock after stalls, for which I had no term.

The residue of e6, 6.5 us above the forecast, is not resolved. Why the same amount of VectorE work cost the changed kernel 19 us more than the kernel before is shown only in part: the hold-up is some 4 of it, and e7, which moved the pairs apart, gave back 4.3. I take the rest to be order too (all steps in 20 units, a lead without small work), but that is argued and not shown: no run put the old order into the new kernel.

**Tile 5 and the rest: 4.1 us less, forecast 2.** The bound of 4, by the rule of the page SBUF — State Buffer of the Trainium skill (section 🔬 SBUF: two separate sides) alone, was the right end of the range; b2 gives the same 4.0. The trace agrees: the gate's first operation takes 683 ns there instead of 1099.

**The rivals.** (a), "VectorE eats the gain", 1123 to 1133, reaches the total at its upper end, but not by its own steps: tiles 1 to 4 lost no such gain. It had 6 us more for tile 0 where 29 were needed. (c) gave 1133, which is the measured time by luck: its price is wrong, as a pair takes 26.2 us where two steps and a Gram block took 27.1, though e11 speaks for its mechanism. The chance that was too small was that of (a) in tile 0 alone.

## What to carry to other kernels

Price each stretch by itself, and where an engine has 67 us of work for 61 us of time, write the excess and the stalls as a term, not a middle of a range. When a row of before stands above its pure work, find what fills it before you rebuild the stretch from pure work. And when two edits go together, ask what each would do alone: here each alone gave next to nothing.

## What the runs showed of the hardware

- A VectorE operation with its inputs in SBUF waits out a GpSimd instruction that runs: 1.93 us for an operation of 0.32. It goes the other way too: of two equal products of GpSimd (`x` with the mask, 128x512) the one beside VectorE's unbroken inversion in group 0 stands for 11.0 us (31.96 to 43.00), the one behind it for 1.3.
- Cutting GpSimd's instruction in four gave 6.4 us (ratio 0.9708 against 0.9763) without leaving anything out, although GpSimd's own time for 14 blocks and a half rose to 40.5 us, from 27.6 for 14.
- The same subtraction of 768 columns takes 1973 ns on GpSimd and 949 ns on VectorE.
- A VectorE operation with one input in PSUM was not held up: 684 and 680 ns, and 549 and 548 for the subtraction from the state product.
- The state product of a pair (x16 in the rows) takes 1.70 us start to start ahead of big matmuls and 1.85 ahead of the mask product's smaller tiles.
- Behind four stalls of tile 0 (TensorE busy for 1.58 to 2.05 of 4.00 us) its granted clock stood at 1.2 GHz for 17.1 us together, nearly all of it busy. Without the stalls (e6) it did not fall.
